# Fourier mixer and two feed-forward layers: first transform with 128 stationary columns from the third round on, x of batch 0 in eight transfers

## The edit

The stationary block of x covers both halves of the channels (128 columns) in rounds 2 to 7 of batch 0, so one matmul stands where two did; rounds 0 and 1 and batch 1 keep 64 columns. The layout of x in HBM and SBUF changes so that a partition's part of a round is one run of 4 KB (before: two of 2 KB). Batch 0 comes in eight transfers of a round each (before: six, of one or two rounds), three of them in flight at first and each further one issued when the third before it has landed. The mixing weights go out behind the sixth transfer (before: behind the third), the first part of f once the sixth has landed, and the constants once the mixing weights have. The engines' work on the mixing weights moves to later rounds.

```diff
-X_RANGES = ((0, 1), (1, 2), (2, 4), (4, 6), (6, 7), (7, 8)), ((0, 2), (2, 4), (4, 6), (6, 8))
+X_RANGES = tuple((t, t + 1) for t in range(ROUNDS)), ((0, 2), (2, 4), (4, 6), (6, 8))
+AHEAD = 3
+WIDE = range(2, ROUNDS)
...
-        x_shape = [P, ROUNDS, DC, RCH * N2]
+        x_shape = [P, ROUNDS, RCH, DC * N2]
...
-                sp.dma_start(xt[b][:, at, :, :], x[b, at, :, :, :].rearrange("t c p n -> p t c n")).then_inc(x_in[b][i], 16)
+                sp.dma_start(xt[b][:, at, :, :], x[b, at, :, :, :].rearrange("t p m n -> p t m n")).then_inc(x_in[b][i], 16)
...
-            for i in range(3):
+            for i in range(AHEAD):
                 load_x(0, i)
-            sp.dma_start(wraw[:, 0:2, :, :], w_mix).then_inc(w_in, 16)
-            load_x(0, 3)
+            for i in range(AHEAD, ROUNDS):
+                sp.wait_ge(x_in[0][i - AHEAD], 16)
+                load_x(0, i)
+                if i == 5:
+                    sp.wait_ge(x_in[0][i - AHEAD + 1], 16)
+                    sp.dma_start(wraw[:, 0:2, :, :], w_mix).then_inc(w_in, 16)
+            sp.wait_ge(x_in[0][5], 16)
             load_f(0)
-            for i in range(4, 6):
-                sp.wait_ge(x_in[0][i - 2], 16)
-                load_x(0, i)
-            sp.wait_ge(x_in[0][4], 16)
+            sp.wait_ge(w_in, 16)
             sp.dma_start(consts[:, :], cst).then_inc(consts_in, 16)
-            sp.wait_ge(x_in[0][5], 16)
+            sp.wait_ge(x_in[0][6], 16)
             load_f(1)
+            sp.wait_ge(x_in[0][7], 16)
             load_x(1, 0)
...
                 for m in range(RCH):
                     for half in range(HALVES):
                         rows = slice(half * N2, half * N2 + N1)
+                        if n in WIDE:
+                            mm = pe.matmul(bank[:, round_bank(n, half), m * 2 * K1:(m + 1) * 2 * K1],
+                                           xt[b][rows, t, m, :], c1s[rows, :], start=True, stop=True)
+                            if m == RCH - 1:
+                                mm.then_inc(dft1_done[half], DC)
+                            continue
                         for c in range(DC):
                             mm = pe.matmul(bank[c * N2:(c + 1) * N2, round_bank(n, half), m * 2 * K1:(m + 1) * 2 * K1],
-                                           xt[b][rows, t, c, m * N2:(m + 1) * N2], c1s[rows, :], start=True, stop=True)
+                                           xt[b][rows, t, m, c * N2:(c + 1) * N2], c1s[rows, :], start=True, stop=True)
...
-                if n == 2:                     # ScalarE: rounds the first mixing matrix
+                if n == 5:
...
-                if n == 4:                     # ScalarE: rounds the other two
+                if n == 6:
...
-                if n == 3:                     # VectorE: sum of the mixing matrices
+                if n == 5:
...
-                if n == 6:                     # VectorE: low part of that sum
+                if n == 7:
```

More of the change, by code:

```diff
@@ L1812 @@
     n = (64 * np.arange(N1)[:, None] + 47 * np.arange(N2)[None, :]) % SEQ
-    xd = np.zeros((BATCH, ROUNDS, DC, HALVES, N2, RCH, N2), x.dtype)
-    xd[:, :, :, :, 0:N1] = x[:, n, :].reshape(BATCH, N1, N2, DC, ROUNDS, HALVES, RCH).transpose(0, 4, 3, 5, 1, 6, 2)
-    xd = xd.reshape(BATCH, ROUNDS, DC, P, RCH * N2)
+    xd = np.zeros((BATCH, ROUNDS, HALVES, N2, RCH, DC, N2), x.dtype)
+    xd[:, :, :, 0:N1] = x[:, n, :].reshape(BATCH, N1, N2, DC, ROUNDS, HALVES, RCH).transpose(0, 4, 5, 1, 6, 3, 2)
+    xd = xd.reshape(BATCH, ROUNDS, P, RCH, DC * N2)
     w_mix = np.stack([w_i, w_r], 0).reshape(2, DC, P, DIM).transpose(2, 0, 1, 3)
```

## The computation

```python
def _attn_ref(x, w_r, w_i, b_r, b_i):          # x: (2, 3008, 256) fp32
    X = np.fft.rfft(x, axis=1)
    Yr = X.real @ w_r - X.imag @ w_i + b_r
    Yi = X.real @ w_i + X.imag @ w_r + b_i
    Yr = np.sign(Yr) * np.maximum(np.abs(Yr) - 0.01, 0.0)   # Yi likewise
    return np.fft.irfft(Yr + 1j * Yi, n=x.shape[1], axis=1)

def reference(...):                            # 6016 tokens, d_ff = 2048
    x = attn(...).reshape(6016, 256)
    h = x @ moe_w_in;  x = (h * np.cos(h)) @ moe_w_out
    h = x @ moe2_w_in; return (h * clip(h + 3, 0, 6) / 6) @ moe2_w_out
```

## The kernel as it stood

| | us |
|---|---|
| median of 3 runs | 1136.13 |
| lowest, highest | 1135.9, 1138.26 |
| the profiled execution | 1135.18 |
| its span | 1133.3 |

### Its profile

How to read it: one execution, slowest core, us unless ns; L and a number is a source line. 1 busy time by engine, 2 the same in 40 slices (tenths; PEclk the granted TensorE clock), 3 DMA queues, 4 the chain that set the end, 5 groups by cost and what they waited for, 6 DMA issues and landing times.

```text
span 1133.3 us, 19018 instructions
## 1 busy us (share of the span) xinstructions
PE 1120.1 (99%) x6694; PEld 956.3 (84%) x6694; DVE 791.5 (70%) x1129; ACT 856.0 (76%) x1472; POOL 772.1 (68%) x646
## 2 busy tenths in 40 slices
PE   6999999999999999999999999999999999999998
PEld 6999999888888888888888888888888888888898
DVE  2678857788888888888888877755555555555544
ACT  2567767779888888889898988677667677677664
POOL 1456687867868768668678999857558558557454
PEclk6999999999999999999999999999999999999999
DMA  8754454010020020010121210100200200200100
GB/s 279 258 161 142 139 203 163 14 57 1 1 75 1 1 75 1 10 66 1 38 70 43 93 57 1 45 31 1 75 1 1 75 1 1 71 1 1 38 1 33
DMA packets 34837, 65.79 MB, mean 58 GB/s; under 512 B 3224, under 2 KB 13720, under 8 KB 34504
## 3 DMA queue, kind: packets, MB, share of 16 engines
q1 hardware_dynamic: 34600, 64.56, 16.9%
q10 hardware_dynamic: 144, 0.02, 0.0%
HBM read 40.20 MB, written 24.48 MB: 57 GB/s over the span
## 4 chain that ended last, share of the span: by engine, by line
PE 95%; DMA 3%; DVE 1%; SPq 0%; ACT 0%; POOL 0%; issue 0%; DVEq 0%
PE banks L765 42%; PE banks L743 37%; PE banks L701 3%; PE banks L721 3%; DMA xt<-in_x 2%; PE banks L605 2%; PE banks L672 2%; PE banks L658 1%; PE banks L637 1%; PE banks L638 1%; PE banks L640 1%; PE banks L620 1%; DMA w<-in_w_ff 1%; PE banks L587 1%; PE banks L624 0%; PE banks L621 0%
## 5 line engine op out<-in xcount | busy, mean ns | idle before, releaser
L1653 POOL TENSOR_TENSOR gb_lo<-gb,gbh 128x512 fp32r<-128x512 f32 (+1 forms) x352 | 467.1, 1338 | 262.2 <-ACT gbh L1139 259.5
L1139 ACT ACTIVATE gbh<-gb 128x512 fp32r<-128x512 f32 (+1 forms) x352 | 218.7, 621 | 72.0 <-DVE gb L1389 59.0
L765 PE MATMUL banks<-gb_lo,w1h 128*128 128x512 f32 (+1 forms) x704 | 272.4, 387 | 0.0
L765 PE MATMUL banks<-gbh,w_lo 128*128 128x512 f32 (+1 forms) x704 | 272.4, 387 | 0.0
L765 PE MATMUL banks<-gbh,w1h 128*128 128x512 f32 (+1 forms) x704 | 272.4, 387 | 0.0
L1389 DVE SCALAR_TENSOR_TENSOR gb<-gb,banks 128x512 f32<-128x512 f32 (+1 forms) x144 | 96.8, 672 | 134.6 <-ACT gb L1132 134.6
L765 PEld LDWEIGHTS banks<-gbh,w_lo 128*128 128x128 f32 x704 | 132.2, 188 | 25.9
L765 PEld LDWEIGHTS banks<-gb_lo,w1h 128*128 128x128 f32 x704 | 132.2, 188 | 25.9
L765 PEld LDWEIGHTS banks<-gbh,w1h 128*128 128x128 f32 x704 | 132.2, 188 | 25.8
L1126 ACT ACTIVATE gb<-gb,half_pi 128x512 f32<-128x512 f32 x160 | 115.2, 720 | 33.8 <-DVE gb L1376 33.1
L743 PE MATMUL banks<-th,sh 128*128 128x512 f32 (+1 forms) x352 | 136.4, 388 | 0.0
(11 more groups left out here) (136 smaller groups left out, 2114.3 us busy)
## 6 DMA issues: line engine op xcount, KB each, us to landing
t<-x_spill SPq DMA_DIRECT2D x20, 512.0 KB, 4.8
w<-in_w_ff SPq DMA_DIRECT2D x32, 256.0 KB, 3.8
v<-y_spill SPq DMA_DIRECT2D x24, 260.0 KB
xt<-in_x SPq DMA_DIRECT2D x6, 1024.0 KB, 7.5
y_spill<-y SPq DMA_DIRECT2D x24, 256.0 KB, 2.1
x_spill<-yt SPq DMA_DIRECT2D x10, 512.0 KB, 3.5
out_y<-yt SPq DMA_DIRECT2D x10, 512.0 KB, 3.5
x_spill<-xs SPq DMA_DIRECT2D x10, 470.0 KB, 3.7
```

Of the source, the lines that this page charges most:

```text
L765: mm = pe.matmul(bank[:, y_bank(tile) + c, 0:w], wt[:, at:at + P], a[:, 0:w], start=(p == 0 and e == 0 and n == 0), stop=(p == PAIRS - 1 a ...
L1139: act.activation(gbh[n % RING_H][:, 0:w], gb[n % RING_G][:, 0:w], ACT.Copy).then_inc(b_gh, 1)
L1653: pool.tensor_tensor(gbl[n % RING_G][:, 0:w], gb[n % RING_G][:, 0:w], gbh[n % RING_H][:, 0:w].bitcast(fp32), ALU.subtract).then_inc(b_gl, 1)
```

## On the chip

About level: a run takes 0.36% more time than it did.

The changed kernel takes 1140.65 us (median of 10 runs, 1138.45 to 1142.93), the kernel before beside it 1136.28 us (10 runs); the ratio is 1.0036 with a 95% interval of 1.0023 to 1.0049. It is slower, by 2.6 to 5.6 us.

What follows compares the result with a forecast made beforehand. DMA (x of batch 0, f, the next layer's first weights) was taken to bound until about 41 us, then TensorE. Lost transfer time of 2.2 us plus 0.3 us for longer rows gave 2.5 us: 1133.6 us, between 1131.4 and 1136.6 us.

Steps and rivals of the forecast that it cites:

- The last x: Last x transfer of batch 0, landing at 18.57 us before; with three transfers always in flight it should land near 16 us.
- the weights to shift with it: The next layer's first weights, landing at 41.15 us before, keep their order behind x and move earlier with it.
- A round with 128 columns: One round of batch 0's first transform in the new form, priced at 1 to 2 us against some 2.1 us.
- beside the path: TensorE's time in the first transform was taken not to count, since DMA set the pace until about 41 us.
- the wait for the weights: TensorE's 0.46 us standstill after 42 us, as ScalarE awaits weights; reached about 5 us earlier, half given back there.
- The closed hole: Slow x transfers before 18.57 us, 122 and 252 against 406 GB/s: 2.2 us lost; 2.5 us with longer rows' 0.3.
- The strongest way to the other side: TensorE, 3 us idle before the weights, drops to half clock: 3 us more, 1136.7 us; slower overall had 0.12.

## Afterwards

### Why the prediction was wrong

I forecast 1133.6 us and a gain; the kernel took 1140.65 us, 0.36% more than before (interval 0.23% to 0.49%).

The main cause is the 128-column form of the first transform. Its six rounds took 3.4 us each, 20.7 us without a pause, where the old rounds run at about 1.8 us each at the same half clock and, with all their waits, were done at 23.3 us; now they were done at 29.1 us. The old kernel with only this form took 1141.42 us (4 runs) beside 1135.76 us, and its last instruction came 6.2 us later. The change with 64 columns kept took 1135.54 us, within the noise of the kernel before.

Point by point:

- The last x was to land near 16 us, and the weights to shift with it: right. It had landed by 16.1 us, the first weights went out 2.1 us earlier, and the rate of the transfers from 14 to 16 and from 16 to 18 us rose from 122 and 252 to 401 and 362 GB/s. (Of the last two transfers of x in the kernel before, only the last went out at 14.54 us; the other went out at 9.04 us.)
- A round with 128 columns was to cost 1 to 2 us, beside the path: this is the step that failed. I had argued that the new form halves the records and works on two halves of the array instead of four quarters, and so priced a round at no more than the 2.1 us read for the old one, without a price for the load of the stationary block. That load sets the pace: with the moving operand cut in two, so that every block is loaded twice, a record still took 104 ns (107 ns uncut). A load takes one column a cycle: for 128 columns 107 ns at the lower clock and 54 ns at the upper, for 64 columns 53 ns at the lower where the next load goes into the same column half of the array, and 27 ns where loads alternate between the column halves, as in the old form, since two then run side by side. So the new form halves the records and makes each about four times as dear: 32 * 107 ns = 3.4 us against 64 * 29 ns = 1.8 us a round (29 ns with the ends counted in). The Trainium skill, TensorEngine Tiling (Array Packing), section Key Properties, says that different tiles can load and multiply in parallel; these runs agree for the two column halves (27 ns a record against 53 ns) and not for the two row halves, whose loads came one after the other (107 ns with 128 columns, 53 ns with 64).
- TensorE was to come about 5 us earlier to the wait for the weights: wrong, and not only by the dearer form. It started the second transform 5.75 us later with it. And with 64 columns and the new transfers the last 49 records of the first transform started at 21.69 us, to the hundredth when they did before. TensorE ran dry of its own program: it stopped for 1.11, 2.91 and 0.83 us, 127 records apart; with 12 records less ahead of them the stops moved by 12 records; and each ended 1.3 to 1.5 us after a transfer of instructions had landed. The old kernel had stops of 1.15 and 1.11 us at such places, and its rows said so with idle time put down to nothing but "issue". With two transfers in flight instead of three there was no stop, but TensorE waited 5.2 us for x. That the instructions wait behind x in the DMA engines is the explanation I hold; the runs show that the instructions were late and that with two transfers in flight no stop was left, and not what held them up.
- The closed hole was to be worth 2.5 us: oversized. Alone, with 64 columns, it moved the last instruction of the profiled execution by 1.3 us, and the median by nothing that can be told from zero. Since TensorE started the second transform no earlier, only what it then lost up to its fifth second transform could be won: 0.7 us of wait for the weights, and 0.5 us by a clock that rose earlier in that execution. My sum let TensorE come early enough to use all of it.
- The strongest way to the other side, that TensorE idles longer before the weights and its clock falls: it didn't occur. TensorE had no idling there at all.

The sum for the changed kernel in the traces: 5.75 us of later start, 1.0 us won back behind it, 4.7 us at the last instruction. The medians say 4.4 us. In the profiled execution the first 128 records already ran at the lower clock (3.66 us, where other traces have 2.2 to 2.4 us), so a part of its later start is the clock of that execution.

### What to carry to other kernels

Before two narrow stationary blocks are made one wide one, price the loads and not the count of instructions: where the moving operand is short (48 columns here), the load sets the pace, and a fp32 block of 128 columns cost about four times one of 64 where the 64-column blocks alternate between the column halves, and twice one of 64 where they don't. Idle time of TensorE that ends in "issue", at equal distances of records, was its own program arriving late here; the stops were 2.3 to 2.8 us together with the old transfers and 4.9 to 7.4 us with three in flight (64 columns in every round of batch 0, usual order), so data that came earlier bought nothing. Before a transfer's gain is counted, ask what TensorE would do with the data at that moment.

### What the runs showed of the hardware that was not expected

- A short matmul with 128 stationary columns in fp32 cost 107 ns a record at the lower clock and 54 ns at the upper, and 107 ns too when it streamed 24 columns instead of 48 (104 ns in the mean, with a start at the upper clock).
- With 64 stationary columns at the lower clock the order mattered: 27 ns a record when loads alternate between the column halves, 53 ns when the same column half follows, with 48 and with 24 moving columns alike. Going to another row half did not help.
- TensorE's program came in blocks of 127 records (a load and a matmul each). In the kernels with stops a block began at the earliest 1.3 us after the transfer that brought it had landed. With three transfers of x in flight, 4.5 to 8.0 us lay between the ends of two stops, while the records of a block took 3.7 us at the lower clock.
- TensorE was 100% busy in the profile for 20.7 us of 128-column rounds and stayed at the lower level of its clock; it rose only in the mixing that followed, near 38 us. The granted clock in the rows was 1.00 all that time (this trace has no record of the clock before 37.9 us), while the same second transform took 2.08 us both there and where the rows say 0.50 (1.09 us later on): where durations and the granted clock differ, the durations are to be believed.
